# Strassen's seven products for the second matrix product too, in a phase of its own

## The edit

The second product of a block becomes seven products as well, over 8 steps (`kt`) each, with the gated hidden rows as one operand and sums and differences of w_out's quarters as the other. It is a phase of its own: the pairs run first without anything between the seven products (but for the end of the tile before), and leave their four gated quarters in memory; then 56 steps follow. In block 0 a step is 2 x 3 matmuls of 480 columns; in the others 4 x 3 matmuls of 256 columns. Products that are added accumulate in one bank after the earlier sum has been copied out ("kept"), in both phases. GpSimd makes the sums of the gated rows (S1 to S4), in place, and during the attention the sums of w_out's quarters (T1 to T4), which go to a scratch tensor in DRAM and are read again in each block. Biases are put in when the rows are split.

```diff
-PRODUCTS = ((A11, B11, 0), (S2, T2, 2), (S1, T1, 1), (S4, B22, 3), (A12, B21, 0), (S3, T3, 2), (A22, T4, 3))
+PRODUCTS = ((A11, B11, 0), (S1, T1, 1), (S2, T2, 0), (S4, B22, 1), (S3, T3, 0), (A12, B21, 2), (A22, T4, 0))
+OUT_PRODUCTS = ((G_EVEN_2ND, 1, W_B11, 0), (G_ODD_2ND, 1, W_B21, 1), (G_EVEN_2ND, 1, W_T2, 0), (G_EVEN_1ST, 2, W_T1, 1),
+                (G_EVEN_1ST, 0, W_T3, 0), (G_ODD_2ND, 0, W_B22, 1), (G_ODD_1ST, 1, W_T4, 0))
+KTS = NF // 2
+OUT_STEPS = 7 * KTS
+ENTRIES = OUT_STEPS // 2
+AHEAD = 3
+DVE_ENTRIES = 16
...
+            def store_sums(r):
+                sp.wait_ge(sums_made, 4 * (r + 1))
+                sp.dma_start(w_sums[r * P:(r + 1) * P, :], sums_raw).then_inc(sums_stored, 16)
...
+            def sum_w_out(r, i):
+
+                b11, b12, b21, b22 = (sums_raw[:, a * HALF:(a + 1) * HALF] for a in range(4))
+                pool.wait_ge(sums_raw_loaded, 16 * (r + 1))
+                if i:
+                    pool.wait_ge(sums_made, 4 * r + i)
+                to, one, other = ((b11, b12, b11), (b12, b22, b12), (b22, b22, b11), (b21, b21, b22))[i]
+                nc.gpsimd.tensor_tensor(to, one, other, ALU.subtract).then_inc(sums_made, 1)
...
+            def sum_g_s2(s2, kt):
+                w = width(s2)
+                s1, a11 = g_place(G_EVEN_1ST, kt)[:, 0:w], g_place(G_EVEN_2ND, kt)[:, 0:w]
+                pool.wait_ge(s_ready, OUT_STEPS * s2 + KTS * O_A11B11 + kt + 1)
+                pool.wait_ge(g_s1_summed, KTS * s2 + kt + 1)
+                nc.gpsimd.tensor_tensor(a11, s1, a11, ALU.subtract).then_inc(g_s2_summed, 1)
...
                 for k in range(2):
                     for t, (w, x) in enumerate(((wh, xh), (wh, xl), (wl, xh))):
-                        last = nc.tensor.matmul(bank_of[bank][:, 0:width(i)], w[:, k * P:(k + 1) * P], x[:, k, :],
-                                                start=(k + t == 0), stop=(k == 1 and t == 2))
+                        last = nc.tensor.matmul(to[:, 0:width(i)], w[:, k * P:(k + 1) * P], x[:, k, :],
+                                                start=(j in (P_A11B11, P_S1T1, P_A12B21) and k + t == 0),
+                                                stop=(k == 1 and t == 2), skip_group_check=True)
...
+                for kt in range(KTS):
+                    n = OUT_STEPS * s2 + KTS * j + kt
+                    if kt % 2 == 0:
+                        pe.wait_ge(*t_done(n // 2))
+                    pe.wait_ge(s_ready, n + 1)
+                    th, tl = (t[:, kt % 2 * HALF:(kt % 2 + 1) * HALF] for t in t_parts(n // 2))
+                    sh, sl = (g[:, 0:w] for g in s_parts(n))
+                    first, final = starts and kt == 0, kt == KTS - 1
+                    if s2 == 0:
+                        for c in range(2):
+                            piece = slice(c * P, (c + 1) * P)
+                            for i, (t, g) in enumerate(((th, sh), (th, sl), (tl, sh))):
+                                last = nc.tensor.matmul(banks[c][:, 0:w], t[:, piece], g, start=first and i == 0, stop=final and i == 2,
+                                                        skip_group_check=True)
+                    else:
+                        for c in range(4):
+                            piece, cols = slice(c * P, (c + 1) * P), slice(c % 2 * HALF, (c % 2 + 1) * HALF)
+                            for i, (g, t) in enumerate(((sh, th), (sh, tl), (sl, th))):
+                                last = nc.tensor.matmul(banks[c // 2][:, cols], g[:, piece], t,
+                                                        start=first and i == 0 and c % 2 == 0, stop=final and i == 2,
+                                                        skip_group_check=True)
+                    last.then_inc(out_step_done, 1)
...
-                    product(q, P_A11B11)
-                    second_piece(mm, f, 0)
-                    product(q, P_S2T2)
-                    second_piece(mm, f, 1)
...
-                second_product(M0 + 2 * s2, NF - 2)
-                second_product(M0 + 2 * s2, NF - 1)
-                for f in range(NF - 2):
-                    second_product(M0 + 2 * s2 + 1, f)
...
+                    for j in range(1, 8):
+                        product(q, j)
+                        if q == 0:
+                            second_piece(M0 - 1, NF - 2 + (j - 1) // 4, (j - 1) % 4)
+                    if q == 0:
+                        second_piece(M0 - 1, NF - 1, KT - 1)
+                for j in range(7):
+                    out_product(s2, j)
...
+                for m in range(2, OUT_STEPS):
+                    split_s_lo(s2, m)
+                    if m % 2 == 0 and 4 <= m < 2 * DVE_ENTRIES:
+                        split_t_lo(ENTRIES * s2 + m // 2)
+                    if m == 19:
+                        add_out_c11(s2)
+                    if m == 43:
+                        add_out_c22(s2)
+                    if m == 51:
+                        add_out_c12(s2)
```

More of the change, by code:

```diff
@@ new lines, in rows_raw_three, with rows_four, rows_three @@
+        def rows_raw_three(q):
+            return raw_area(8192 + 4 * HALF if q % 2 == 0 else 14080, 3 * HALF)
+        def rows_four(q, low):
+            return rows_parts(q, low)[:, 0:4 * HALF].rearrange("p (a c) -> p a c", a=2)
+        def rows_three(q, low):
+            return rows_parts(q, low)[:, 4 * HALF:7 * HALF]
+        more_g = area(9984, 2048).rearrange("p (a b t) -> p a b t", a=2, b=2)
+        kept_a11b11, kept_s1t1, u2 = (raw_area(12032 + i * TMAX, TMAX) for i in range(3))
+        sums_raw = raw_area(13952, 1024)
@@ L369, in bass_chunked_attention_two_ffn @@
         result_stored = sem("result_stored")
[L370 to L374, removed]
+        sums_raw_loaded = sem("sums_raw_loaded")
+        sums_made = sem("sums_made")
+        sums_stored = sem("sums_stored")
+        b2_ready = sem("b2_ready")
+        rows_loaded = [sem("rows_loaded0"), sem("rows_loaded1")]
         rows_summed = sem("rows_summed")
@@ L400, in bass_chunked_attention_two_ffn @@
         c21_gated = sem("c21_gated")
+        g_s1_summed = sem("g_s1_summed")
+        g_s2_summed = sem("g_s2_summed")
+        g_s3_summed = sem("g_s3_summed")
+        g_s4_summed = sem("g_s4_summed")
+        s_hi_done = sem("s_hi_done")
+        s_ready = sem("s_ready")
+        out_step_done = sem("out_step_done")
+        t_loaded = [sem(f"t_loaded{i}") for i in range(RING)]
+        t_hi_done = sem("t_hi_done")
+        t_dve_ready = sem("t_dve_ready")
+        t_pool_ready = sem("t_pool_ready")
+        out_a11b11_kept = sem("out_a11b11_kept")
+        out_u2_kept = sem("out_u2_kept")
+        out_s1t1_kept = sem("out_s1t1_kept")
+        out_c11_ready = sem("out_c11_ready")
+        out_c22_ready = sem("out_c22_ready")
+        out_c12_ready = sem("out_c12_ready")
+        out_c21_ready = sem("out_c21_ready")
+        out_stored = [sem("out_stored0"), sem("out_stored1")]
         block = ctx.enter_context(nc.Block())
@@ new lines, in load_t @@
+            def load_t(n):
+                s2, e = divmod(n, ENTRIES)
+                j, a = divmod(e, KTS // 2)
+                if n == 0:
+                    sp.wait_ge(g_used, NF * (M0 - 1) + 8)
+                    sp.wait_ge(sums_stored, 16 * 2 * KTS)
+                if n >= RING:
+                    sp.wait_ge(out_step_done, 2 * (n - RING + 1))
+                if e in (2, 3):
+                    sp.wait_ge(product_done, 7 * PAIRS * (s2 + 1))
+                part = OUT_PRODUCTS[j][2]
+                to = t_raw(n).rearrange("p (k c) -> p k c", k=2)
+                if part < 3:
+                    f, half = {W_B11: (0, 0), W_B21: (1, 0), W_B22: (1, 1)}[part]
+                    rows = (w_out2 if s2 else w_out1).rearrange("(k f p) c -> f p k c", f=2, p=P)
+                    sp.dma_start(to, rows[f, :, 2 * a:2 * a + 2, half * HALF:(half + 1) * HALF]
+                                 ).then_inc(t_loaded[n % RING], 16)
+                else:
+                    first = ((KTS if s2 else 0) + 2 * a) * P
+                    sp.dma_start(to, w_sums[first:first + 2 * P, (part - 3) * HALF:(part - 2) * HALF]
+                                 .rearrange("(k p) c -> p k c", p=P)).then_inc(t_loaded[n % RING], 16)
@@ L544, in load_x2 @@
             def load_x2(i):
[L545 to L548, removed]
+                sp.wait_ge(product_done, 7 * PAIRS * i)
+                w = width(i)
+                first, last = start_of(M0 + 2 * i), start_of(M0 + 2 * i) + 2 * w
@@ L550, in store_result @@
+                if last > start_of(M0):
+                    for stored in out_stored:
+                        sp.wait_ge(stored, 16 * 2)
+                sp.wait_ge(result_stored, 16 * M0)
+                for t, k, half in ((T1, 0, 0), (B22, 2, 0), (B11, 0, 1), (B21, 2, 1)):
+                    sp.dma_start(raw_of(i, t), x2_view[:, k:k + 2, first + half * w:first + (half + 1) * w]
+                                 ).then_inc(x2_in_loaded, 16)
             def store_result(mm):
```

(140 more changed lines are left out.)

578 lines of the change are left out of this document (304 added, 274 removed).

## What the kernel has to compute

```python
# q, k, v: (4, 8, 768, 64); attention over chunks of 32 with a window and 8 memory rows
x = attn(q, k, v, mem_k, mem_v)            # as (3072 tokens, 512)
def moe(x, w_in, w_out, s, b):             # w_in (512, 2048), w_out (2048, 512)
    r = np.maximum(x @ w_in, 0.0)
    return (s * (r * r) + b) @ w_out
def moe2(x, w_in, w_out):
    h = x @ w_in
    return (h * (1 / (1 + np.exp(-1.702 * h)))) @ w_out
out = moe2(moe(x, *moe_params), *moe2_params)      # (3072, 512) float32
```

## Where the time went without the edit

| | |
|---|---|
| time, median of 3 | 1171.09 us (1170.78 to 1171.61) |
| span of the profiled execution | 1168.5 us |
| TensorE matmul busy | 1160.8 us (99%), 6026 matmuls |
| TensorE weight load busy | 1015.7 us (87%) |
| VectorE busy | 905.7 us (78%) |
| ScalarE busy | 667.2 us (57%) |
| GpSimd busy | 351.6 us (30%) |
| chain that ended last, TensorE's share | 97% |
| of it, line of the seven products (L949) | 26% |
| of it, line of the second product, tokens as output rows (L906) | 22% |
| of it, line of the second product, tokens as output columns (L908) | 22% |

### One profiled run, no edit

One profiled execution on the slowest core, in us unless ns is written; L12 is line 12 of the kernel. 1 busy time (PEld: TensorE's weight loads), 2 busy tenths in 40 slices (PEclk: granted clock), 3 DMA queues, 4 the chain that ended last, 5 costly groups with the idle time before them and its releaser, 6 DMA issues.

```text
span 1168.5 us, 19044 instructions
## 1 busy us (share of the span) xinstructions
PE 1160.8 (99%) x6026; PEld 1015.7 (87%) x6026; DVE 905.7 (78%) x2261; ACT 667.2 (57%) x1787; POOL 351.6 (30%) x356
## 2 busy tenths in 40 slices
PE   8999999999999999999999999999999999999998
PEld 5999999999988888888888888888888888888887
DVE  7788877878887887668898777878577888677663
ACT  6787767766766765344456554447344555444452
POOL 4654111111111111324642134640246421244300
PEclk9999999999999999999999999999999999999999
DMA  8764222322332240113333334224233234222231
GB/s 152 167 150 85 64 48 58 78 57 51 76 59 64 51 122 13 36 55 111 122 100 124 100 106 144 68 76 135 80 101 119 85 103 129 86 68 73 73 117 63
DMA packets 167688, 104.25 MB, mean 89 GB/s; under 512 B 99495, under 2 KB 144039, under 8 KB 167591
## 3 DMA queue, kind: packets, MB, share of 16 engines
q1 hardware_dynamic: 166368, 102.82, 32.6%
q10 hardware_dynamic: 1223, 0.23, 0.1%
HBM read 89.26 MB, written 13.76 MB: 88 GB/s over the span
## 4 chain that ended last, share of the span: by engine, by line
PE 97%; ACT 1%; POOL 1%; DVE 1%; issue 0%; POOLq 0%; DVEq 0%
PE psum L949 26%; PE psum L908 22%; PE psum L906 22%; PE psum L881 15%; PE psum L826 3%; PE psum L849 3%; PE psum L837 2%; PE psum L814 1%; PE psum L813 1%; PE psum L750 1%; PE psum L785 0%; ACT arena L1055 0%; ACT arena_raw L1061 0%; PE psum L775 0%; PE psum L798 0%
## 5 line engine op out<-in xcount | busy, mean ns | idle before, releaser
L949 PE MATMUL psum<-weights 128*128 128x512 f32 (+1 forms) x1344 | 337.6, 386 | 0.0
L949 PEld LDWEIGHTS psum<-weights 128*128 128x128 f32 x1344 | 252.2, 188 | 49.2
L908 PE MATMUL psum<-g_hi,weights 128*128 128x384 f32 (+1 forms) x768 | 223.4, 363 | 0.0
L881 PE MATMUL psum<-arena,weights 128*128 128x384 f32 (+1 forms) x960 | 215.7, 360 | 0.0
L1484 DVE TENSOR_TENSOR arena_raw<-psum,arena_raw 128x512 f32<-128x512 f32 (+1 forms) x160 | 109.0, 681 | 84.4 <-PE psum L949 82.6
L881 PEld LDWEIGHTS psum<-arena,weights 128*128 128x128 f32 x960 | 166.4, 188 | 8.8 <-DVE ffn L1441 0.2
L693 POOL TENSOR_TENSOR arena_raw<-arena_raw,small 96x256 f32<-96x256 f32 x96 | 58.6, 610 | 301.2 <-DVE small L1399 301.2
L908 PEld LDWEIGHTS psum<-g_hi,weights 128*128 128x128 f32 x768 | 139.3, 188 | 8.8
L908 PE MATMUL psum<-g_lo,weights 128*128 128x384 f32 (+1 forms) x384 | 138.2, 360 | 0.0
L663 POOL TENSOR_TENSOR arena_raw<-arena_raw 128x256 f32<-128x256 f32 x32 | 30.1, 939 | 306.9 <-DMA arena_raw<-in_moe_w_in_dram 189.3
L906 PE MATMUL psum<-weights,g_hi 128*128 128x512 f32 x384 | 118.2, 389 | 0.0
(11 more groups left out here) (128 smaller groups left out, 2117.1 us busy)
## 6 DMA issues: line engine op xcount, KB each, us to landing
arena_raw<-in_moe_w_out_dram SPq DMA_DIRECT2D x128, 256.0 KB, 4.0
arena_raw<-in_moe_w_in_dram SPq DMA_DIRECT2D x64, 256.0 KB, 3.1
arena_raw<-in_k_dram SPq DMA_DIRECT2D x31, 240.0 KB
arena_raw<-in_v_dram SPq DMA_DIRECT2D x30, 240.0 KB
arena_raw<-x_scratch SPq DMA_DIRECT2D x3, 2048.0 KB, 10.1
arena_raw<-in_q_dram SPq DMA_DIRECT2D x31, 192.0 KB
out_dram<-result SPq DMA_DIRECT2D x5, 1024.0 KB, 5.1
result<-in_moe_w_in_dram SPq DMA_DIRECT2D x16, 256.0 KB, 4.1
```

Source lines behind the costliest of these rows:

```text
L881: last = nc.tensor.matmul(dst, w[:, kt * P:(kt + 1) * P], x, start=(kt + i == 0), stop=(kt == KT - 1 and i == 2))
L908: last = nc.tensor.matmul(acc[c][:, 0:n], w[:, piece], g, start=start, stop=stop)
L949: last = nc.tensor.matmul(bank_of[bank][:, 0:width(i)], w[:, k * P:(k + 1) * P], x[:, k, :], start=(k + t == 0), stop=(k == 1 and t == 2))
```

## A guess before measuring

The prediction took TensorE to bound the blocks: 10.5 us and 18.5 us saved make 29 us, less 6 us for short waits and 2 us for the tail, from 1171.09 us to a forecast of 1150 us, range 1131 to 1176.

## On the chip

Run time went up by 6.5%.

The kernel became slower: 1246.53 us (1244.43 to 1249.2) against 1171.09 us, a ratio of 1.0645 (95% interval 1.063 to 1.066), 75 us more.

A forecast was written before the change was run, and what follows sets the result against it.

The forecast's parts named there:

- What TensorE does: In the second product: 10.5 us saved in the 480-wide block, 18.5 us in three 512-wide blocks, 29 us in all.
- The strongest rival that was named: In 512-wide blocks: 128-column weight loads can't hide, 150 ns per matmul, 42 us lost, about 1203 us; slower had chance 0.18.
- VectorE beside GpSimd: In the new phase: VectorE's work takes 75 to 80 us beside TensorE's 80.6, with GpSimd's operations up to 1.44 us alongside.
- 6 us of short waits: Over the blocks: 6 us of TensorE's 29 us gain was taken to be lost to short waits.
- short waits on kept banks: In the first phase: the second product's matmuls no longer fill these waits; no separate size, 6 us for all short waits.
- 2 us for the tail: At the kernel's end: the last quarter leaves in one store, costing 2 us.
- the sums of w_out beside the path: During the attention: making these sums stays beside the path; no cost was counted.

## Looking back

### Why the prediction was wrong

The prediction said 1150 us (1131 to 1176), faster; the kernel took 1246.5 us.

**The main cause.** GpSimd's sums of the gated rows, 24 a block of 1.7 us and more, block VectorE, and cost 65.6 of the 75.4 us. A VectorE operation on two SBUF operands that is issued while a GpSimd operation on SBUF runs waits until that ends and then takes its own 0.55 us more: 1.77 us where it takes 0.68 alone, 2.87 us beside a GpSimd operation of 1024 columns. VectorE's low parts, the difference of an operand and its high part, then set the pace of the new phases (VectorE is busy 101 of 107 us in block 1). With these sums cut to 8 columns, the rest left out, the kernel took 1181.0 us instead of 1246.5, and VectorE was busy 74 us in that phase with the same 89 operations. With needless full-width operations of GpSimd put behind the small sums it took 1233.0 us, in one execution, and VectorE was busy 92 us. A part of that return has another path, as these operations also hold up GpSimd's own low parts of w_out: TensorE waited 14.2 us for those, against 6.6 us in the kernel after and none with the small sums alone; so up to 6.6 of the 65.6 us, too, can be waits for GpSimd itself. The contention is shown by the small sums and the timelines together; that it goes by who begins first is read from the timelines alone. The Trainium skill states it in "SBUF — State Buffer", section "Who interferes with whom": a VectorE instruction with two SBUF inputs contends with a GpSimd instruction that reads SBUF, and the one that comes second fully blocks. The trace agrees, with 1.77 us against 0.68 us and each blocked operation ending some 0.55 us after GpSimd's. VectorE's operations with one input in PSUM keep their 676 to 684 ns in these phases; in the kernel with the needless operations of GpSimd two of them take 1.27 us together from 813.96 on, while a GpSimd operation runs from 813.45 to 814.94.

**What TensorE does.** Predicted: 218 ns for a 480-column matmul, 120 ns for one of 256 columns, 29 us saved. Right: 118 ns in an undisturbed window of the new phase, 81.7 us for its 672 matmuls in block 3 where the sums were small. Adding up the shortest that was measured of each phase (79.0 for the first, 3 x 76.1 and 3 x 81.7) and an estimate of 336 x 218 ns = 73.2 us for block 0's second gives 625.6 us where the blocks of before took 651 us: by that estimate 25 us saved. The strongest rival that was named, a 128-column weight load of 188 ns that can't hide behind 256 columns, did not occur: in 20 us of full work 169 matmuls were done.

**The step that failed: VectorE beside GpSimd.** Predicted: 75 to 80 us of VectorE in a phase at 0.68 to 0.98 us for a low part, GpSimd running next to it with operations of up to 1.44 us, and 6 us of short waits in all. The amount of work was right: with the sums small VectorE was busy 74 us. The length of one was not: it averaged 1.1 to 1.4 us in block 1, VectorE was busy 101 us, GpSimd's sums took 1.7 to 1.9 us, and the blocks lost about 100 us (725.1 - 625.6) against TensorE's own time, of which 59 us go with the sums in the traced executions. The rows of before held the warning. Its low parts were 684 ns in one group and 976 ns in another of the same shape, and the prediction read that as a mild slowing in proportion to GpSimd's load. It is a waiting time of up to a whole GpSimd operation, paid each time the two meet, and the change put 24 new operations of 1.7 us exactly where VectorE's work is densest, and behind waits that line the two up: a sum is released by the end of a low part (one starts at 792.17 us, 0.08 us after it), so it starts while VectorE is in the next low part, and the one after that, begun at 792.61 us, takes 1.78 us.

**First phases.** Predicted: short waits on kept banks. Wrong for blocks 1 to 3: 76.1 us for 336 matmuls, 226 ns each, no wait. Block 0's lost 7.7 us to another thing, rows loaded behind a store; with that load ahead of the store it took 79.0 instead of 86.7 us.

**The tail and the attention.** Predicted: 2 us for the tail, the sums of w_out beside the path. The first matmul of the blocks starts at 515.6 us instead of 513.9 us, so all that stands ahead of the blocks, the sums among it, costs 1.7 us. From the last matmul (its start) to the end of the span were 3.6 us before and 4.4 us after, 0.8 us more.

**What of the loss is not the sums.** All of w_out's low parts on VectorE took 8.7 us off the change (1237.8 us). With the small sums, these low parts moved too and two loads in another order the kernel took 1163.1 us, 0.68% under the kernel before. That is 8 us, and it is no gain of a kernel that computes the result, because most of the sums are left out of it. Which part of the last 15 us over TensorE's time is VectorE's own work and which the order of its operations was not tried. The halved granted clock was granted for about 41 us of the blocks after, always behind stretches in which TensorE waited. At half the clock the matmuls stood 400 ns (480 columns) and 213 ns (256 columns) apart instead of 218 and 118 ns, which makes some 16 us, by my estimate, of the 100 us lost. The second phase of block 3, which had the full clock throughout, took 94.8 us where it took 81.7 us with the small sums. So the clock adds to the loss and does not explain it.

### What to carry to other kernels

Before work is moved to an idle GpSimd, look at what VectorE does meanwhile: if it works on two SBUF operands, each meeting costs it the rest of a GpSimd operation, and GpSimd's share of busy time says nothing of that. Two groups of the same shape with different means are a sign of waiting, to be looked up in the timeline, not a rate to interpolate. And the less TensorE has to do in a step, the sooner the engines that prepare its operands are the bound: an eighth fewer columns here came with 24 operand sums more in each new phase.

### What the runs showed of the hardware that was not expected

- The blocking goes both ways, by who begins first. In the kernel with small sums and needless full-width operations of GpSimd, such an operation that begins at 813.45, just behind VectorE's of 813.35, takes 1.49 us, and the one of 815.06, just ahead of VectorE's, takes 1.04 us.
- The price of a meeting grows with the GpSimd operation: VectorE's 512 columns took 1.77 us beside 512 columns of GpSimd and 2.87 us beside 1024.
- A 256-column matmul with its own 128-column load keeps a pace of 118 ns although the load is shown at 188 ns and more: the records of the loads overlap one another and the matmul before.
- After waits of TensorE of 3.7 and 5.5 us the granted clock stood at half for 6.8 us (in the kernel with small sums and all of w_out's low parts on VectorE, once in block 1's second phase and once in block 0's first). In the kernel after it also stood at half for 3.4 us behind a wait of 1.7 us. Such a wait cost more than its own length: in the kernel after the first phase of block 0 lost 7.7 us to one of 5.6 us.
